# Spectral filter and two feed-forward layers on one core: a new place for two products in each step, shorter GpSimd instructions, an earlier rounding

**Profile.** One profiled execution on the slowest core, in us unless ns is written; L12 is line 12 of the kernel. 1 busy time (PEld: TensorE's weight loads), 2 busy tenths in 40 slices (PEclk: granted clock), 3 DMA queues, 4 the chain that ended last, 5 costly groups with the idle time before them and its releaser, 6 DMA issues.

```text
span 1207.5 us, 22116 instructions
## 1 busy us (share of the span) xinstructions
PE 1177.0 (97%) x7802; PEld 1060.3 (88%) x7802; DVE 925.7 (77%) x1341; ACT 813.9 (67%) x1330; POOL 272.8 (23%) x283
## 2 busy tenths in 40 slices
PE   8998999999999999999999999999999999999997
PEld 5666899999999999999989889999999999999997
DVE  4777877878778787787886567787777878777776
ACT  2466666665666656666565477887788778778876
POOL 6675544334443344431200000000000000000000
PEclk9999999999999999999999999999999999999999
DMA  9882011202112122020001730101001000001100
GB/s 284 275 221 83 23 44 53 97 36 75 44 53 96 44 66 82 15 88 18 1 19 35 290 128 1 36 35 35 1 34 34 18 16 34 34 0 34 36 18 18
DMA packets 37908, 77.12 MB, mean 64 GB/s; under 512 B 3392, under 2 KB 24640, under 8 KB 37184
## 3 DMA queue, kind: packets, MB, share of 16 engines
q1 hardware_dynamic: 37824, 76.02, 19.1%
HBM read 45.86 MB, written 30.15 MB: 63 GB/s over the span
## 4 chain that ended last, share of the span: by engine, by line
PE 91%; DVE 4%; issue 2%; ACT 1%; DMA 1%; POOL 0%; SPq 0%; DVEq 0%; ACTq 0%
PE bank L553 21%; PE bank L555 21%; PE bank L554 21%; PE bank L750 6%; PE bank L749 6%; PE bank L748 6%; PE bank L486 2%; PE bank L527 2%; PE bank L515 2%; PE bank L497 2%; DVE h L1203 1%; DVE h_lo L1208 1%; DMA f<-filt 1%; PE bank L746 1%; DVE h L1189 1%
## 5 line engine op out<-in xcount | busy, mean ns | idle before, releaser
L553 PE MATMUL bank<-xn_hi,gv_hi 128*128 128x250 f32 (+1 forms) x1008 | 284.4, 282 | 3.0 <-ACT h L844 1.6
L554 PE MATMUL bank<-xn_lo,gv_hi 128*128 128x250 f32 (+1 forms) x1008 | 281.7, 279 | 0.0
L555 PE MATMUL bank<-xn_hi,gv_lo 128*128 128x250 f32 (+1 forms) x1008 | 280.8, 279 | 0.0
L989 ACT CAST rt_hi<-right 128x750 fp32r<-128x750 f32 (+1 forms) x192 | 177.5, 930 | 81.5 <-DVE right L1267 51.3
L1275 DVE TENSOR_TENSOR rt_lo<-right,rt_hi 128x750 fp32r<-128x750 f32 (+1 forms) x192 | 204.7, 1072 | 25.5 <-ACT rt_hi L989 21.4
L553 PEld LDWEIGHTS bank<-xn_hi,gv_hi 128*128 128x128 f32 x1008 | 190.0, 188 | 11.3 <-ACT h L844 1.8
L554 PEld LDWEIGHTS bank<-xn_lo,gv_hi 128*128 128x128 f32 x1008 | 190.4, 189 | 7.6
L555 PEld LDWEIGHTS bank<-xn_hi,gv_lo 128*128 128x128 f32 x1008 | 190.8, 189 | 0.0
L750 PE MATMUL bank<-rt_hi,out_both 128*128 128x250 f32 (+1 forms) x672 | 187.9, 280 | 0.0
L749 PE MATMUL bank<-rt_lo,out_both 128*128 128x250 f32 (+1 forms) x672 | 187.1, 278 | 0.0
L875 ACT CAST h_hi<-h 128x500 fp32r<-128x500 f32 (+1 forms) x144 | 88.3, 613 | 142.9 <-DVE h L1196 90.1
(11 more groups left out here) (125 smaller groups left out, 2169.1 us busy)
## 6 DMA issues: line engine op xcount, KB each, us to landing
out_both<-wrec SPq DMA_DIRECT2D x8, 896.0 KB, 8.2
x_ring<-x SPq DMA_DIRECT2D x16, 384.0 KB, 8.5
f<-filt SPq DMA_DIRECT2D x8, 768.0 KB, 11.5
by_j<-w_b SPq DMA_DIRECT2D x4, 1536.0 KB, 6.3
z_ring<-by_j SPq DMA_DIRECT2D x32, 192.0 KB, 4.1
mid<-staged SPq DMA_DIRECT2D x20, 250.0 KB, 2.3
yin<-mid SPq DMA_DIRECT2D x10, 500.0 KB, 3.6
out<-staged SPq DMA_DIRECT2D x20, 250.0 KB, 2.1
```

The costliest lines, as they stand in the source:

```text
L553: nc.tensor.matmul(acc, hi, xh, start=first, stop=False, skip_group_check=shared)
L554: nc.tensor.matmul(acc, hi, xl, start=False, stop=False, skip_group_check=shared)
L555: return nc.tensor.matmul(acc, lo, xh, start=False, stop=final, skip_group_check=shared)
L989: nc.scalar.copy(rt_hi[p % 2][:, a0:a1, 0:h], right[p % 2][:, a0 + 1:a1 + 1, 0:h]).then_inc((rh1_done, rh2_done)[part], 1)
```

**Timings so far.**

- median of 3 runs: 1210.76 us (1210.28 to 1212.16)
- the profiled execution's own time: 1209.25 us
- its span: 1207.5 us
- TensorE busy, share: 1177.0 us, 97%
- VectorE busy, share: 925.7 us, 77%
- ScalarE busy, share: 813.9 us, 67%
- GpSimd busy, share: 272.8 us, 23%
- granted TensorE clock, mean: 0.998

**Task.**

```python
def reference(x, filt_r, filt_i, ...):          # x (2, 3008, 256)
    y = irfft(rfft(x, axis=1) * (filt_r + 1j * filt_i), n=3008, axis=1)
    x = y.reshape(6016, 256)
    # first layer, d_ff = 1536
    xn = x / sqrt(mean(x * x, axis=-1) + 1e-6) * rms_g
    g, val = xn @ w_gate, xn @ w_val
    x = (silu(g) * val) @ w_out
    # second layer, d_ff = 2048
    h = x @ w_in
    return (s * relu(h) ** 2 + b) @ w_out2
```

**Change tried.** It does five things. On TensorE `sixth(g)` moves from behind `down(g - 2, 1, 0)` to a place ahead of all four down products, and `fifth(g)` moves behind all of them. On ScalarE the first rounding of the second layer's input, `x2_high(0, 0)`, moves from behind the last step into step 3 of the last tile. On VectorE its remainder `x2_low(0, 0)` moves from behind the step loop into step 4 of the last tile. On GpSimd the squares of a tile, one instruction of 1000 columns, become four of 250. The sum of the halves and the remainder `ss_lo`, one instruction of 500 columns each, become two of 250 each; the rounded part `ss_hi` stays one instruction.

```diff
@@ tensor @@
-                pe.wait_ge(ssl_done, t)
+                pe.wait_ge(ssl_done, 2 * t)
@@
                 open1(g)
                 seventh(g - 1)
+                sixth(g)
                 down(g - 2, 0, 0)
                 down(g - 2, 0, 1)
                 if j == 1 and t + 1 < TILES2:
                     sums(t + 1)
                 close1(g - 1)
                 down(g - 2, 1, 0)
-                sixth(g)
+                down(g - 2, 1, 1)
                 fifth(g)
-                down(g - 2, 1, 1)
                 if run_at(g):
                     step4(*run_at(g))
@@ scalar @@
+                if j == 3 and t + 1 == TILES2:
+                    x2_high(0, 0)
...
-            x2_high(0, 0)
             keep3(STEPS - 1)
@@ vector @@
                 sum22(g - 1)
+                if j == 4 and not following:
+                    x2_low(0, 0)
...
             low(STEPS - 2, 1)
-            x2_low(0, 0)
             bias()
@@ gpsimd @@
-                cols = y[:, :, ring(t)]
-                nc.gpsimd.tensor_tensor(sq[t % 2][:, :, 0:2 * half2(t)], cols, cols, ALU.mult).then_inc(sq_done, 1)
+                w, first = half2(t), ring(t).start
+                for i in range(2):
+                    for k in range(HALVES):
+                        part = y[:, k, first + i * w:first + (i + 1) * w]
+                        nc.gpsimd.tensor_tensor(sq[t % 2][:, k, i * w:(i + 1) * w], part, part, ALU.mult).then_inc(sq_done, 1)
 
             def square_sum(t):
-                if t == 1:
-                    gp.wait_ge(sq_first, 4)
-                else:
-                    gp.wait_ge(sq_done, t - 1)
-                s0, s1 = (sq_of(t)[:, k, 0:2 * half2(t)] for k in range(HALVES))
-                nc.gpsimd.tensor_tensor(s0, s0, s1, ALU.add).then_inc(ss_done, 1)
+                w = half2(t)
+                for i in range(2):
+                    if t == 1:
+                        gp.wait_ge(sq_first, 4)
+                    else:
+                        gp.wait_ge(sq_done, 4 * (t - 2) + 2 * i + 2)
+                    s0, s1 = (sq_of(t)[:, k, i * w:(i + 1) * w] for k in range(HALVES))
+                    nc.gpsimd.tensor_tensor(s0, s0, s1, ALU.add).then_inc(ss_done, 1)
 
             def square_split(t):
-                cols = slice(0, 2 * half2(t))
+                w = half2(t)
+                cols = slice(0, 2 * w)
                 hi, lo = ss_of(t)
-                gp.wait_ge(ss_done, t)
+                gp.wait_ge(ss_done, 2 * t)
...
-                nc.gpsimd.tensor_tensor(lo[:, cols], sq_of(t)[:, 0, cols], hi[:, cols].bitcast(F32),
-                                        ALU.subtract).then_inc(ssl_done, 1)
+                for i in range(2):
+                    cols = slice(i * w, (i + 1) * w)
+                    nc.gpsimd.tensor_tensor(lo[:, cols], sq_of(t)[:, 0, cols], hi[:, cols].bitcast(F32),
+                                            ALU.subtract).then_inc(ssl_done, 1)
```

**After the run.** Faster: a run takes 0.57% less time than it did.

The changed kernel takes 1202.21 us (median of 12 runs, 1200.62 to 1205.87), the kernel before, run beside it, 1210.45 us (12 runs). The ratio is 0.9943, 95% interval 0.9931 to 0.9956: 5 to 8 us less (the two medians alone are 8.2 us apart). The forecast was 1207.5 us, range 1201 to 1212.5.

A forecast was written before the change was run, and what follows sets the result against it. TensorE was taken to bound the kernel, busy 1177.0 of 1207.5 us, so only its waits could be won. The terms, 1210.8 - 1.9 - 4 + 2.5, gave about 1207.5 us, range 1201 to 1212.5.

The forecast's parts named there:

- The main cause: GpSimd and VectorE: pieces of 250 columns let VectorE in sooner, so the 9.5 us of h_lo waits vanish.
- the net gain of the pieces: TensorE's waits: h_lo's goes, about 0.5 us a tile for ss_lo comes back; -4 us net over ten tiles.
- The rounding: Part 2's first product: its wait for VectorE's remainder goes, the rounding moving into the last tile; -1.9 us.
- The new order: TensorE's sixth product waits for ScalarE's copy: 0.1 to 0.2 us a tile, about 1 in tile 10; +2.5 us.
- The way to the other side: GpSimd's pieces, held up by VectorE, end 1.5 us late in ten tiles: about 1214 us; slower had 0.17.

**Why the prediction was right in direction and half the size.**

The forecast was 3.3 us less, in three terms; 6.9 us less were measured by the ratio (5.3 to 8.4 us by its interval).

**The main cause, as forecast:** GpSimd's long instructions on the squares held VectorE up, once a tile, and VectorE's late remainder h_lo held up TensorE. With GpSimd's squares, sums and remainders in pieces of 250 columns alone the kernel took 1200.87 us against 1208.42 us, ratio 0.9937, 5.6 to 9.5 us less. The h_lo remainder beside the squares fell from 1.77 to 1.07 us, and the waits for it, 9.5 us in nine tiles, are gone. One reading of the forecast was off: it had the remainder end where GpSimd's instruction ended, but that one ended at 353.51 us and the remainder at 354.05 us.

**The term that was mis-sized:** the net gain of the pieces was put at 4 us, made of a 0.92 us wait that goes and a 0.5 us wait for GpSimd's result that comes. The second came out: some 0.47 us a tile by the starts of the matmuls. The first was too small. 0.92 us is the idle figure, and it begins at the modelled end of an overlapped matmul; by the starts the wait cost 1.15 us. So a tile gained about 0.68 instead of 0.42 us. Tile 10 gained more, a wait of 2.16 us by its idle figure giving way to one of 1.00 us. The whole stretch from the row sums of tile 2 to those of tile 11 shrank by 6.6 us with the pieces alone (445.27 to 438.65 us).

That the second came out is in part luck. The forecast had GpSimd's work end 7.3 to 7.9 us after its start, but its own terms do not give that: squares, sums and remainders growing from 4.67 to 5.3 us, added to 5.84 us, make 6.5 us, ahead of the 7.0 us at which the row sums were due, and so no wait. It was 7.11 us, since VectorE holds the pieces up in turn: of the four on the squares two took 0.61 us and two, begun while a VectorE remainder or sum was running, about 1.04 us.

**The rounding** of the second layer's first input, moved earlier, was put at 1.9 us. Alone it gave 1205.74 us, ratio 0.9975, that is 1.7 to 4.4 us, and the trace shows the 1.93 us wait gone and nothing in its place.

**The new order** of products on TensorE was said to cost 2.5 us and to cover nothing, and that held, somewhat too low: alone it made the kernel slower, 1213.36 against 1208.42 us, and undone in the changed kernel it gave 1197.67 us, ratio 0.9913 against 0.9943. Moving the sixth product ahead of the down products leaves as much work as before between a step's third product and the down products that need it: that stretch loses the sixth product of one step and gains the one of the next. What does change is that the sixth product needs ScalarE's copy 3.4 us sooner (three down products and the fourth and third product no longer stand ahead of it). In tile 10 that is a 0.87 us wait (about 1 us forecast), in step 2 of other tiles a stall of 0.24 us (0.1 to 0.2 us forecast). With the sixth product later in step 2 alone, a trace was 1.7 us shorter in that stretch, of the 3.2 us that the old order everywhere gives. The rest lies in short stalls of other steps, in which h_lo is late beside GpSimd's remainders of the second layer's weights; that was read from rows and not tested.

**The way to the other side** that was named, GpSimd's pieces held up by VectorE, exists but is smaller: the four squares took 3.16 us, not the 2.6 us that their size alone suggested (four times 0.66 us), and the wait that it makes stayed at 0.47 us. Its price was also added up too low: a wait of 1.5 us in each of ten tiles in place of the 0.5 us of the forecast is 10 us more, about 1217 us and not 1214.

**What the change left:** it cut more than was needed. With the squares whole and only the sum and remainder in two pieces each, with the old order, the kernel took 1193.84 us: the chain through VectorE has about 2 us of slack, the excess of its three instructions fell from 3.1 to 2.0 us, and GpSimd was done in time. With all pieces, the old order and the row sums 0.69 us later on TensorE it took 1191.89 us, some 10 us below the changed kernel. These two do not separate by their intervals.

**What to carry to other kernels.**

Where two engines hold each other up, cut the long instructions of the one that is off the path only until the other's chain fits in its slack, and then look at when the cut engine's own result is due; moving its consumer may be worth nearly as much as the cut (about 6 us here). Before moving a product forward, find the copy that it waits for: that copy is now needed sooner, even if every other distance stays. Price a short TensorE wait by the starts of the matmuls around it: the idle figure left out 0.2 to 0.3 us of each here, and losses of 0.17 to 0.33 us had no idle figure at all.

**What the runs showed of the hardware.**

- A VectorE instruction with two inputs in SBUF waits for the end of the GpSimd instruction that is running, and how long follows the latter's size: the same 0.68 us remainder took 1.77 us beside one of 1000 columns (1.85 us), and 1.07 us beside pieces of 250. In the rows read it ends 0.53 or 0.54 us after the GpSimd instruction that was running when it started (353.51 and 354.05 us in the kernel before; 353.16 and 353.70 us in the changed one, where it meets the second of four pieces). Those that read a PSUM bank kept their length: 0.67 us for the sum at 357.95 us in the kernel before, beside a GpSimd rounding. The Trainium skill, page "SBUF — State Buffer", section "Who interferes with whom", gives that rule: a VectorE instruction with two SBUF inputs contends with a GpSimd instruction that reads SBUF. By its section "SBUF: two separate sides" the one that starts first has the shared ports for its whole instruction. The trace agrees: VectorE's 0.68 us ran almost whole behind GpSimd's end, in 0.54 us.
- It goes both ways: a square of 250 columns took 0.61 us where it began ahead of VectorE's remainder and 1.04 us where it began while that was running; the sum of halves, 1.26 us where VectorE's instruction came behind it, took 1.56 us where it began while VectorE's was still running, and the rounding ss_hi took 0.93 us in the kernel before and 0.60 us where none ran beside it.
- Cutting is not free on the side that is cut: GpSimd's work for one tile grew from 5.84 to 7.11 us with nine instructions instead of four, and to 6.54 us with six (squares uncut).
